# Stage D of the filter dealt out over B and C of the next batch, with tiled B and C

### Which function is being tuned?

```
batch, seq, dim = 8, 2496, 256                     # all float32
X = rfft(x, axis=1)                                # the filter
y = irfft(X * (filt_r + 1j*filt_i), n=seq, axis=1)
x = y.reshape(19968, 256)
for each of two mixtures of 8 experts (256 -> 1024 -> 256):
    pick an expert per row by argmax(x @ w_gate), weight it by a softmax
    x = gate * (relu(x @ w1[e]) @ w2[e])           # the second one adds x, and skips rows with x @ w_skip <= 0
```

### What does the change do?

- B's matrix is split by real and imaginary part, padded to 64 columns: four matmuls a step instead of two, each on 64 of the columns of the array, two frequencies side by side; real parts of both frequencies stand in one half of the PSUM bank's columns, imaginary parts in the other.
- VectorE does the whole complex product: two multiplications out of PSUM as before, now 128 partitions, then a subtraction and an addition of 128 x 256 each into `filtered`.
- C takes 64 rows (one frequency) in each of its four matmuls, two frequencies on two halves of the rows, into two banks. It has one buffer of two banks, which A also uses.
- D of batch b-1 is dealt out: in step i of B and C of batch b, TensorE does B(i), D(i-2), transposes (i-3), logits (i-4), C(i-1). D has one PSUM bank and the transposes another.
- A runs two batches ahead. D's inputs come into a ring `c_in` of three chunks (four pieces of 256 columns each), no longer into `rows`; the last batch's results go to a second tile that lies over the filter tables.
- VectorE routes a batch in one go, after the steps of B and C, no longer between them. ScalarE issues the loads of `x`. GpSimd puts a sign into the imaginary filter table once.

The diff, cut to its core:

```diff
...
-        mb, mc = sb("mb", [PB, U, PB]), sb("mc", [PB, U, 2, PB])
-        fr, fi = sb("fr", [PB, U, D]), sb("fi", [PB, U, D])
+        mb, mc = sb("mb", [PB, U, 2, HALF]), sb("mc", [2 * HALF, UP, 2, PB])
+        filters = sb("filters", [2 * HALF, (2 * UP + 1) * D])
+        fr = filters[:, 0:(UP + 1) * D].rearrange("p (u d) -> p u d", d=D)
+        fi = filters[:, (UP + 1) * D:].rearrange("p (u d) -> p u d", d=D)
+        sign = sb("sign", [2 * HALF, UP])
...
-        filtered = sb("filtered", [PB, 2, 2, 2 * D])
+        scaled = sb("scaled", [2 * HALF, 2, 2, 2, D])
+        filtered = sb("filtered", [2 * HALF, 2, 2, D])
+        c_in = sb("c_in", [PA, NS_D, 4 * D])
...
+        rows = sb("rows", [PA, G, ROW])[:]
+        end_rows = filters[0:PA, 0:G * ROW].rearrange("p (g r) -> p g r", r=ROW)
...
-        pad_ps = [ps(f"p_ad{i}", [PA, 2 * D]) for i in range(2)]
         p_b = [ps(f"p_b{i}", [128, 2 * D]) for i in range(2)]
-        p_c = [ps(f"p_c{i}", [PA, 2 * D]) for i in range(2)]
+        p_cc = ps("p_c", [128, 2, 2 * D])
+        p_c = [p_cc[0:PA, i] for i in range(2)]
+        p_a = p_c
+        p_d, p_t = ps("p_d", [PA, 2 * D]), ps("p_t", [128, 2 * D])
...
+                if c >= NS_D:
+                    sp.wait_ge(d_done, GP * b + 2 * (c - NS_D) + 2)
+                elif past(b, 1):
+                    sp.wait_ge(d_done, GP * (b - 1) + 2 * (NC - NS_D + c) + 2)
+                sp.dma_start(c_in[:, c % NS_D].rearrange("p (g d) -> p g d", d=D), src).then_inc(d_loaded[c], 16)
...
+            def beside_bcd(b, d):
+                if b is not None:
+                    rows_stored(b)
+                    load_b(b, 0)
+                if d is not None:
+                    load_d(d, 3)
+                    load_d(d, 4)
+                if b is not None:
+                    load_b(b, 1)
+                if d is not None:
+                    load_d(d, 5)
+                if b is not None:
+                    load_b(b, 2)
+                    load_b(b, 3)
+            def beside_a(a, d):
+                store_a(a, 0)
+                back_stored(d)
+                for c in range(NS_D):
+                    load_d(d, c)
+                    store_a(a, c + 1)
+                for c in range(NS_D + 1, NC):
+                    store_a(a, c)
...
+            beside_a(2, 0)
+            with sp.Fori(1, B - 2) as b:
+                beside_bcd(b + 1, b - 1)
+                beside_a(b + 2, b)
+            beside_bcd(B - 1, B - 3)
...
+                nc.gpsimd.tensor_tensor(fi[:, at], fi[:, at], sign[:, at].unsqueeze(2).broadcast_to(
+                    [2 * HALF, (hi - lo) // 2, D]), ALU.mult).then_inc(fi_signed, 1)
...
+                if fetch and gp % 2 == 1:
+                    src = x_t[b_at(b + 1), :, 4 * c:4 * c + 4].rearrange("b p g d -> (b p) g d")
+                    act.dma_start(xin[:, 4 * c:4 * c + 4], src).then_inc(x_in[c], 16)
...
+            def beside_bcd(b, d):
+                for i in range(1, UP + 3):
+                    if d is not None and 0 <= i - 3 < GP:
+                        copy_t(d, i - 3)
+                    if i <= UP:
+                        copy_c(b, i - 1)
+            def beside_a(a, t, fetch=True):
                 for gp in range(GP):
-                    act.wait_ge(t_done, GP * b + gp + 1)
-                    if past(b, 1) or gp >= 2:
-                        act.wait_ge(logits_done, GP * b + gp - 1)
-                    nc.scalar.activation(row_t[:, gp % 2], p_b[gp % 2][:, 0:4 * PA], ACT.Copy).then_inc(t_copied, 1)
-                    if last and gp == 9:
-                        exp(*HALVES[0])
-            copy_a(0)
-            copy_c(0)
-            copy_a(1)
-            copy_t(0)
-            with act.Fori(1, B - 1) as b:
-                copy_c(b, b - 1)
-                copy_a(b + 1)
-                copy_t(b)
+                    copy_a(a, gp, fetch)
+                    if gp == 1 and t is not None:
+                        exp(t)
...
+            def filter_b(b, up):
+                for i, (lo, hi) in enumerate(U_CHUNKS):
+                    if not past(b, 1) and lo == 2 * up:
+                        dve.wait_ge(tables_in[i], 16 * 4)
+                        dve.wait_ge(fi_signed, i + 1)
+                dve.wait_ge(b_done, UP * b + up + 1)
+                parts = p_b[up % 2][:].rearrange("p (c d) -> p c d", c=2)
+                both = lambda x: x.broadcast_to([2 * HALF, 2, D])
+                nc.vector.tensor_tensor(scaled[:, up % 2, 0], parts, fr[:, 0:2] if up == 0 else both(fr[:, up + 1:up + 2]),
+                                        ALU.mult)
+                nc.vector.tensor_tensor(scaled[:, up % 2, 1], parts, both(fi[:, up:up + 1]),
+                                        ALU.mult).then_inc(b_scaled, 1)
+                dve.wait_ge(b_scaled, UP * b + up + 1)
+                if past(b, 1) or up >= 2:
+                    dve.wait_ge(c_done, UP * b + up - 1)
+                nc.vector.tensor_tensor(filtered[:, up % 2, 0], scaled[:, up % 2, 0, 0], scaled[:, up % 2, 1, 1],
+                                        ALU.subtract)
+                nc.vector.tensor_tensor(filtered[:, up % 2, 1], scaled[:, up % 2, 0, 1], scaled[:, up % 2, 1, 0],
+                                        ALU.add).then_inc(b_filtered, 1)
+            def copy_d(b, gp):
+                dve.wait_ge(d_done, GP * b + gp + 1)
+                to = end_rows if isinstance(b, int) and b == B - 1 else rows
+                if to is rows and gp % 2 == 0 and past(b, 1):
+                    dve.wait_ge(scattered[gp // 2], 16 * 4 * b)
+                nc.vector.tensor_copy(to[:, 2 * gp:2 * gp + 2, 0:D],
+                                      p_d[:].rearrange("p (g d) -> p g d", g=2)).then_inc(d_copied, 1)
+            def beside_bcd(b, d):
+                for i in range(UP + 1):
+                    if i < UP:
+                        filter_b(b, i)
+                    if d is not None and 0 <= i - 2 < GP:
+                        copy_d(d, i - 2)
...
+            beside_bcd(1, 0)
+            route(0)
+            with dve.Fori(2, B - 1) as b:
+                beside_bcd(b, b - 1)
+                route(b - 1)
+            beside_bcd(B - 1, B - 2)
+            nc.vector.memset(end_rows[:, :, D:], 0.0).then_inc(set_up, 1)
+            dve.wait_ge(set_up, 8)
+            route(B - 2)
+            for gp in range(GP):
+                copy_d(B - 1, gp)
...
+            def stage_b(b, up):
+                for i, (lo, hi) in enumerate(U_CHUNKS):
+                    if lo == 2 * up:
+                        if not past(b, 1):
+                            pe.wait_ge(tables_in[i], 16 * 4)
+                        pe.wait_ge(b_loaded[i], 16 * b + 16)
+                if past(b, 1) or up >= 2:
+                    pe.wait_ge(b_scaled, UP * b + up - 1)
+                for c in range(2):
+                    for i in range(2):
+                        mm = nc.tensor.matmul(p_b[up % 2][i * HALF:(i + 1) * HALF, c * D:(c + 1) * D],
+                                              mb[:, 2 * up + i, c], b_in[:, 2 * up + i], start=True, stop=True)
+                mm.then_inc(b_done, 1)
+            def stage_c(b, up, banks_copied):
+                pe.wait_ge(b_filtered, UP * b + up + 1)
+                if up == 0:
+                    pe.wait_ge(a_copied, banks_copied)
+                if past(b, 1) or up >= 1:
+                    pe.wait_ge(c_copied, UP * b + up)
+                for c in range(2):
+                    for i in range(2):
+                        at = slice(i * HALF, (i + 1) * HALF)
+                        mm = nc.tensor.matmul(p_cc[0:PB, i, 0:D], mc[at, up, c], filtered[at, up % 2, c],
+                                              start=(c == 0), stop=(c == 1))
+                mm.then_inc(c_done, 1)
+            def stage_d(b, gp):
+                if gp % 2 == 0:
+                    pe.wait_ge(d_loaded[gp // 2], 16 * b + 16)
+                if past(b, 1) or gp >= 1:
+                    pe.wait_ge(d_copied, GP * b + gp)
+                nc.tensor.matmul(p_d[:], md[:], c_in[:, gp // 2 % NS_D, 2 * D * (gp % 2):2 * D * (gp % 2) + 2 * D],
+                                 start=True, stop=True).then_inc(d_done, 1)
+            def transpose_d(b, gp):
+                pe.wait_ge(d_copied, GP * b + gp + 1)
+                if past(b, 1) or gp >= 1:
+                    pe.wait_ge(t_copied, GP * b + gp)
+                to = end_rows if isinstance(b, int) and b == B - 1 else rows
+                for i in range(2):
+                    for c in range(2):
+                        at = (2 * i + c) * PA
+                        mm = nc.tensor.transpose(p_t[:, at:at + PA], to[:, 2 * gp + i, c * 128:(c + 1) * 128],
+                                                 k["ident"][0:PA, 0:PA])
+                mm.then_inc(t_done, 1)
+            def logits(b, gp):
+                last = isinstance(b, int) and b == B - 1
+                pe.wait_ge(t_copied, GP * b + gp + 1)
```

(202 more changed lines are left out.)

237 lines of the change are left out of this document (68 added, 169 removed).

### What did one profiled run look like?

One profiled execution on the slowest core, in us unless ns is written; L12 is line 12 of the kernel. 1 busy time (PEld: TensorE's weight loads), 2 busy tenths in 40 slices (PEclk: granted clock), 3 DMA queues, 4 the chain that ended last, 5 costly groups with the idle time before them and its releaser, 6 DMA issues. The chain is left out here.

```text
span 2266.9 us, 43472 instructions
## 1 busy us (share of the span) xinstructions
PE 2099.7 (93%) x12309; PEld 1758.5 (78%) x12310; DVE 1121.1 (49%) x2910; ACT 618.6 (27%) x1086; POOL 607.9 (27%) x630
## 2 busy tenths in 40 slices
PE   5999999999987999999899999999998399999996
PEld 2566567666667899999799899899898288898885
DVE  0345345334541456565655656565655445554553
ACT  1322222222210222232322322232322133333332
POOL 0031442242153122322323323323323121211212
PEclk7998999888985999999999999999999699999998
DMA  8867866775755112121212212221212133332211
GB/s 241 249 181 198 223 185 177 218 201 136 231 141 164 53 59 73 54 84 38 82 50 67 68 50 75 61 73 42 61 32 91 48 95 95 103 103 81 85 41 48
DMA packets 175251, 246.83 MB, mean 109 GB/s; under 512 B 21355, under 2 KB 141888, under 8 KB 174831
## 3 DMA queue, kind: packets, MB, share of 16 engines
q1 hardware_dynamic: 123823, 175.12, 27.5%
q0 software_dynamic: 29760, 50.81, 7.0%
q10 hardware_dynamic: 21632, 20.45, 3.2%
HBM read 146.14 MB, written 126.64 MB: 120 GB/s over the span
## 5 line engine op out<-in xcount | busy, mean ns | idle before, releaser
L1364 PE MATMUL mix_p_o<-mix_w_hi,mix_h_hi 128*128 128x266 f32 (+1 forms) x1855 | 534.8, 288 | 15.9 <-DVE mix_rows L1298 6.6
L1364 PE MATMUL mix_p_o<-mix_w_hi,mix_h_lo 128*128 128x266 f32 (+1 forms) x1832 | 521.3, 285 | 0.0
L1364 PE MATMUL mix_p_o<-mix_w_lo,mix_h_hi 128*128 128x266 f32 (+1 forms) x1832 | 521.2, 285 | 0.0
L1103 POOL DMA_INDIRECT out<-mix_rows,mix_out_idx x252 | 246.9, 980 | 453.8 <-DVE mix_rows L1298 380.5
L1364 PEld LDWEIGHTS mix_p_o<-mix_w_hi,mix_h_hi 128*128 128x128 f32 x1855 | 350.0, 189 | 20.9 <-DVE mix_rows L1298 7.8
L1099 POOL DMA_INDIRECT region<-mix_rows,mix_next_idx x168 | 163.5, 973 | 686.6 <-DVE mix_rows L1296 641.9
L1364 PEld LDWEIGHTS mix_p_o<-mix_w_hi,mix_h_lo 128*128 128x128 f32 x1832 | 345.4, 189 | 2.6
L1364 PEld LDWEIGHTS mix_p_o<-mix_w_lo,mix_h_hi 128*128 128x128 f32 x1832 | 346.2, 189 | 0.0
L468 POOL DMA_INDIRECT region<-rows,idx x192 | 192.1, 1001 | 504.4 <-issue 504.4
L1157 ACT ACTIVATE mix_h_hi<-mix_p_h 128x512 fp32r<-128x512 f32 x252 | 150.5, 598 | 579.6 <-PE mix_p_h L1346 577.8
L1258 DVE SCALAR_TENSOR_TENSOR mix_h_lo<-mix_p_h,mix_h_hi 128x512 fp32r<-128x512 f32 x252 | 173.1, 690 | 82.6 <-ACT mix_h_hi L1157 78.1
(11 more groups left out here) (174 smaller groups left out, 2729.1 us busy)
## 6 DMA issues: line engine op xcount, KB each, us to landing
mix_xin<-region SPq DMA_DIRECT2D x65, 520.0 KB, 3.8
stage<-w SPq DMA_DIRECT2D x32, 1024.0 KB, 5.3
stage<-x_t SPq DMA_DIRECT2D x48, 416.0 KB
a_dram<-a_out SPq DMA_DIRECT2D x48, 416.0 KB
c_dram<-c_out ACTq DMA_DIRECT2D x104, 192.0 KB, 2.2
rows<-c_dram SPq DMA_DIRECT2D x48, 416.0 KB
b_in<-a_dram SPq DMA_DIRECT2D x16, 768.0 KB, 9.2
region<-zero_rows SPq DMA_DIRECT2D x16, 520.0 KB, 3.3
```

The lines of the kernel that those rows point to most:

```text
L1103: pool.indirect_dma_start(out=out, out_offset=bass.IndirectOffsetOnAxis(ap=out_idx[:, par, n:n + 1], axis=0), in_=rows[:, par, n, Y:Y + D] ...
L1364: mm = nc.tensor.matmul(p_o[n % 2][:, 0:DX], h[:, f, tok], w[:, f], start=(f == 0 and i == 0), stop=(f == chunks - 1 and i == len(products ...
```

### How fast was the old version?

| | before |
|---|---|
| time, median of 3 (lowest to highest) | 2247.93 us (2242.13 to 2263.12) |
| the profiled execution's own time | 2268.69 us |
| its span | 2266.9 us |
| TensorE busy | 2099.7 us (93%) |
| VectorE busy | 1121.1 us (49%) |
| ScalarE busy | 618.6 us (27%) |
| GpSimd busy | 607.9 us (27%) |
| DMA traffic | 246.83 MB |
| granted TensorE clock, mean | 0.933 |

### What did the forecast say?

TensorE was taken to set the filter's pace. From 2248 us, 56 us less for seven dealt-out batches, 8 less for smaller tables and 6 more for routing gave 2190 us, range 2145 to 2255 with 8 chances in 10.

### What happened to the run time?

The edit cost 0.59% of the run time.

| | before | after |
|---|---|---|
| time, median of 14 runs each (lowest to highest) | 2262.73 us (2241.69 to 2291.45) | 2271.07 us (2266.52 to 2275.94) |
| ratio after to before, 95% interval | | 1.0059 (1.0033 to 1.0084) |
| profiled execution: its time, its span | 2268.69, 2266.9 us | 2274.34, 2272.5 us |
| TensorE, VectorE busy in the span | 2099.7, 1121.1 us | 2070.8, 1199.7 us |
| granted TensorE clock, mean | 0.933 | 0.919 |

What follows compares the result with a forecast made beforehand.

Steps and rivals of the forecast that it cites:

- seven dealt-out batches at 8 us each: Filter loop: each of seven batches whose D is dealt into B and C steps saves 8 us, 56 us together.
- 8 us from smaller tables: Start of the kernel: smaller tables save about 8 us.
- 6 us of routing ahead of the last D: End of the filter: routing the batch before the last, now ahead of the last D, returns about 6 us.
- The size of the step and of the cycle: Filter loop: a step of B, C and D takes 4.3 us, thirteen take 56 us, a cycle about 71 us.
- VectorE and DMA didn't limit the cycle: Filter cycle: VectorE, busy 32.6 of 78 us, has room for two more operations a step; DMA at 0.81 isn't full.
- The forecast's reason for the shorter C: C's four matmuls sit in pairs on two halves of the rows, overlapping only partly: 1.07 us instead of 1.73.
- 0.2 for moving between the layouts: Each step of B, C and D: 0.2 us added for TensorE moving between the layouts.
- The way to slower that was named: B and C: tiled matmuls don't overlap, each costs 1.73 us, step 5.4, cycle some 85, time about 2290 us; slower by over 1% 0.12.

### Why was the prediction wrong?

The forecast was 2190 us, 58 us less than 2248: seven dealt-out batches at 8 us each, 8 us from smaller tables, less 6 us of routing ahead of the last D. Measured were 2271 us, 0.6% slower than the kernel before, which itself measured 2263 in the same rounds.

- **The main cause: what the loop won was given back at its two ends.** The last D, which no longer has anything to be dealt into, took 52.2 us instead of 27.6. TensorE's granted clock was 0.50 there, the 1.2 GHz level, where it had been 1.00 for all but the first pieces; a wait of 5.11 us is also in the 52.2. With five otherwise useless matmuls ahead of it, in the time in which TensorE had been idle, the clock came back, the last D took 25.9 us and the kernel was 20 us faster (2253.8 us, ratio to before 0.997). With two PSUM banks for the last D and no such matmuls, its step stayed at 3.79 us and the kernel took 2268.0 us, so the bank was not the cause. And at the start the A of the third batch waited 20.6 us, with DMA busy at 0.89: 6.97 us for stores of the second batch's A and 13.60 us for its own first store. With loads of inputs taken out of that stretch alone, the waits fell to 13.1 us and the kernel took 2265.6 us. With these loads out, half of B's loads behind the stores and the five matmuls too, the waits were 7.7 us and the kernel took 2245.5 us, ratio to before 0.994 (0.991 to 0.997), 26 us less than the change as it was. Even so it won only some 13 us over the kernel before, where 58 were forecast; the dealt-out pairs themselves won less than was forecast, as said below.
- **The size of the step and of the cycle was right, in part by luck.** The step was forecast at 4.3 us, with 1.07 for B and for C, and measured 4.10, with 1.01 and 1.04. The cycle was forecast at 71 us and measured 72.0, from 79.0: thirteen steps took 53.3 us instead of the forecast 56, the rest of the cycle 18.7 instead of 15, and the two errors nearly cancel. VectorE and DMA didn't limit the cycle, as forecast; DMA's share was 0.70 where 0.81 was forecast. The forecast's reason for the shorter C, halves of the array that run side by side in part, isn't shown: with the matmuls sorted by half, B took 1.02 us and C 1.04 all the same. D, transposes and logits took 2.05 us between B and C and 1.95 on their own, 0.10 more; the forecast allowed 0.2 for moving between the layouts. The Trainium skill's page "TensorEngine Tiling (Array Packing)" says in its section Tiling Modes that a change of tiling mode drains TensorE. What such a drain costs behind B or C would stand in their 1.01 and 1.04 us and can't be told apart here.
- **The tables: near what was forecast, but not isolated.** They were to save 8 us at the start, a figure given without working. The A of the second batch began 7.8 us sooner in the profiled run and 4.3 to 6.6 us sooner in the profiled runs of the five experiments, none of which changes anything ahead of it but the order of matmuls in one. Steps of B and C are shorter there too, so how much of it is the tables isn't shown.
- **The step that failed: "Seven batches have D dealt out, 7 x 8 = 56 us".** It took the gain of a cycle in the middle of the loop, multiplied it by all pairs of a batch's B and C with the D of the batch before, and added nothing for the loop's fill and only 6 us for its end. Six pairs won 37.5 us, 6.3 each, and the last none: 18 us short in all. The last pair has no A ahead of it behind which VectorE could route; its first C waited 4.40 us for VectorE, and its first B took 3.68 us, at half the clock, instead of 1.95. That reading of the last pair is from rows alone; no run took it apart.
- **Missing: the start.** The sum had no term for it. A running two batches ahead means that a third batch's inputs and stores cross DMA before the first dealt-out cycle, while the kernel before did a D there. From 88 us to the second batch's B, DMA moved 231 GB/s over 35 us before (8.1 MB) and 261 over 38 us after (9.9 MB). The average DMA share of a cycle, which the forecast looked at, told nothing of this stretch. The waits cost 20.6 us. The order of SyncE's program may have a part in them, for the third batch's first store was ready 12.8 us before it was issued; no run took that out, nor the first wait, and none told the order from the traffic.
- **Mis-sized: the end.** 6 us were forecast for the routing ahead of the last D. TensorE did wait 5.11 us for it, but the whole last D cost 24.6 us more. The forecast had no term for the clock, though the rows before had already shown the first steps of B in a cycle at half speed (3.53 us for eight matmul instructions, where four took 0.86). The clock had fallen while TensorE did the last transposes and logits of the batch before, with a wait of 0.51 us between them, and stood at 0.50 from 610 us. TensorE was then busy for 10.00 of 10 us in the middle of the last D, and the clock still didn't rise. The kernel before came into its last D at 0.50 as well, did two pieces of D back to back first, and was at 1.00 from 648 us on, 7 us after the start. The Trainium skill's page "TensorE: Matmul & The Clock Gate" says in Part 1 that the throttled state is the default and activity releases it. The two levels, 1.2 and 2.4 GHz, are those seen here, the release by activity alone is not. In the changed kernel some 42 us of work without a gap, to the end of the last D, didn't bring the clock back. Why it stayed at 0.50, and whether the five matmuls worked by their width or by filling the gap, stays open.
- **The way to slower that was named did not happen.** If the tiled matmuls had won nothing, B would have taken 1.73 us; it took 1.01. The kernel came out slower all the same, by its two ends. Any result within 1% of before had been given a chance of 0.14.

The terms close: 18 us short in the pairs, 20.6 in the waits at the start, 18.6 at the last D beyond the 6, and some 6 of small differences (A's pace, mixtures) make the 64 us between the forecast 58 won and the 5.6 lost in the profiled runs. These are one run of each kernel; over all rounds the two kernels differ by some 13 us.

### What carries over to other kernels?

Price a software pipeline by its fill and its drain as well as by its cycle: list what each of the first and last iterations does alone, and what DMA must carry before the first full one. With eight iterations, 45 us at the ends outweigh 7 us a cycle. Look at the granted clock of every stretch in which TensorE's mix of work changes, for a stretch may be fully busy and still take twice its time; five wide matmuls in an idle gap, 6.65 us of work that nobody reads, were here worth 20 us.

### What did the runs show of the hardware?

- With D's 512-column matmuls, transposes and logits in the same order and without gaps, TensorE ran at 1.00 in one kernel (1.95 us a step) and stayed at 0.50 for the whole of the last D in another (3.78 us). With five matmuls of 104 x 512 ahead, 6.65 us long, in place of a wait of 5.11 us, the second kernel ran it at 1.00 too (1.96 us a step). Two matmuls of D without a gap, followed by a wait of 3.40 us, in a run that gave the last D two PSUM banks, did not bring the clock back. In the first kernel two matmuls of D back to back, after a wait of 4.88 us and without a long wait behind them, came ahead of the rise. No run shows which of these differences decides.
- A float32 matmul instruction of 256 columns took 0.126 us on half of the array's columns, 0.130 us on half of its rows, and 0.215 us on 96 x 96 of the whole. The order of the halves made no difference, and whether the halves overlap stays open. The Trainium skill's page "TensorEngine Tiling (Array Packing)" gives up to 2x for a dimension of 64 or less (Theoretical Speedup). Here it was 1.7x.
- A store of 416 KB, queued behind B's loads while DMA was busy at 0.89, set its buffer free 18.6 us after its issue.
